# Loading all tokens first and moving batch 1's first Fourier stage ahead of the layers

## The edit

All tokens of both batches are loaded first, in eight pieces that hold both batches' columns side by side. Batch 1's stage a is no longer placed in the layers: 10 of its 16 chunks follow batch 0's stage a, and 6 follow batch 0's stage c; the last 6 are copied out by VectorE. Its results stay in on-chip memory and are stored to a_scratch behind the loads of layer 1's weights. Stage c of batch 0 has a place on chip for all its chunks; of its 64 rows the first 12 (EARLY) are stored ahead of the first load of stage d, and the other 52 behind it and behind the second of six pieces of layer 1's weights. The pieces of b and of the filter are uneven, VectorE adds a chunk's two products one turn later, and three matmuls on zeros run ahead of stage a.

```diff
+X_PIECES = 8
+GAP1, GAP2 = 10, 6
+BC_PIECES = [(0, 2), (2, 4), (4, 8), (8, 12), (12, 16), (16, 20), (20, 24)]
+C_PIECES = [(0, 4), (4, 8), (8, 12), (12, 16), (16, 20), (20, 22), (22, 24)]
+EARLY = 12
...
-            for p in range(A_PIECES):
+            for p in range(X_PIECES):
                 load_x(p)
+            for p in range(A_CHUNKS // 2):
+                store_a(p)
             for p in range(2):
                 load_filt(p)
-            for p in range(A_PIECES):
-                if p >= 2:
-                    sp.wait_ge(a_stored[p % 2], 32)
-                store_a(p)
-            for s in range(2):
-                sp.wait_ge(a_stored[s], 64)
-            for p in range(BC_PIECES):
+            sp.wait_ge(a_stored, 32 * (A_CHUNKS // 2))
+            for p in range(2):
                 load_b(p)
-                if p >= 1 and p + 1 < BC_PIECES:
-                    load_filt(p + 1)
+            for p in range(2, len(BC_PIECES)):
+                load_b(p)
+                load_filt(p)
             load_w1(0)
-            for p in range(BC_PIECES):
-                store_c(p)
-            for s in range(2):
-                sp.wait_ge(c_stored[s], 96)
+            for p in range(len(C_PIECES)):
+                store_c_early(p)
+            sp.wait_ge(c0_stored, 32 * len(C_PIECES))
             load_d(0)
             load_w1(1)
+            store_c_rest()
+            sp.wait_ge(c_stored, 64)
             load_w1(2)
             load_d(1)
-            sp.wait_ge(prod_ready, BC_CHUNKS)
+            for u in range(3, W1_UNITS):
+                load_w1(u)
+            sp.wait_ge(a_evac, A_CHUNKS + GAP1)
+            store_a1(0, 2 * GAP1)
+            sp.wait_ge(late_evac, GAP2)
+            store_a1(2 * GAP1, NH)
+            sp.wait_ge(a1_stored, 64)
             for p in range(4):
                 load_w2(p)
             load_d(2)
...
             def evac_c(j):
-                if j < BC_CHUNKS and j % 2 == 0 and j >= 4:
-                    act.wait_ge(c_stored[j // 2 % 2], 32 * (j // 4))
...
             for j in range(BC_CHUNKS):
-                products(j)
+                direct(j)
+                if j:
+                    add(j - 1)
+                cross(j)
+            add(BC_CHUNKS - 1)
+            low_of_w1(0)
+            for a in range(A_CHUNKS + GAP1, 2 * A_CHUNKS):
+                late_evac_a(a)
...
+            pe.wait_ge(zeroed, 1)
+            for _ in range(3):
+                nc.tensor.matmul(acc[:, 0, :], idle_fg[:, 0:P], idle_fg[:, :], start=True, stop=True)
             pe.wait_ge(mats_loaded, 16)
-            for a in range(A_CHUNKS):
+            for a in range(A_CHUNKS + GAP1):
                 stage_a(a)
             for j in range(BC_CHUNKS + 2):
                 if j < BC_CHUNKS:
                     stage_b(j)
                 if j >= 2:
                     stage_c(j - 2)
+            for a in range(A_CHUNKS + GAP1, 2 * A_CHUNKS):
+                stage_a(a)
             for k in range(KD):
                 stage_d(0, k)
...
             def spectral(phase, f):
-                if (a := a_place(phase, f)) is not None:
-                    stage_a(a)
```

More of the change, by code:

```diff
@@ L29 @@
 BC_CHUNKS = K2 // 2
-A_PIECES = 4
-BC_PIECES = 6
+X_PIECES = 8
[3 more added lines that the diff above has]
+EARLY = 12
 TOKENS = BATCH * SEQ
@@ L84, in d_place, with piece_of @@
     return ((1, 0), 5) if t == 1 else ((2, t - 2), 8)
[L87 to L91, removed]
+def piece_of(j):
+    return [k0 <= 2 * j < k1 for k0, k1 in BC_PIECES].index(True)
 def b_place(phase, f):
@@ L152, in time_maps @@
     order = order.transpose(0, 2, 1).reshape(N2, -1)
-    i, h, n2 = np.meshgrid(np.arange(NH), np.arange(2), np.arange(M2), indexing="ij")
-    return order, token_at(h * NH + i, n2).reshape(-1)
+    n1, n2 = np.meshgrid(np.arange(M1), np.arange(M2), indexing="ij")
+    return order, token_at(n1, n2).reshape(-1)
 def spectral_mlp(nc, x_in, filt_in, sign_in, mats_in, w1_in, w2_in, out):
@@ L185, in spectral_mlp @@
         mats = at("mats", [4, P])
+        w1h_place = place[0]
         w1h = at("w1h", [W1_COLS], F32R)
@@ L209, in spectral_mlp @@
         w2_raw = at("w2_raw", [W2_COLS])
+        place[0] = w1h_place
+        a_fg = at("a_fg", [NH, DIM])
+        place[0] = w1h_place
+        fft_work = at("fft_work", [W1_COLS])
+        place[0] = w1_place
+        c_fg = at("c_fg", [W1_COLS])
         place[0] = w2_place
-        filt_fg = at("filt_fg", [2, K2, DIM])
-        a_fg = at("a_fg", [2, 8, DIM])
+        x_fg = at("x_fg", [NH, BATCH, DIM])
         place[0] = mlp_place
[L215 to L218, removed]
+        filt_fg = at("filt_fg", [2, 20, DIM])
         place[0] = bg_place
@@ L221, in spectral_mlp @@
         place[0] = bg_place
+        idle_fg = at("idle_fg", [TT])
+        place[0] = bg_place
         x1h, x1l = at("x1h", [KD, TT], F32R), at("x1l", [KD, TT], F32R)
-        place[0] = bg_place
-        x_bg, a_bg = at("x_bg", [2, 2, DIM]), at("a_bg", [2, 2, DIM])
         pre, acc, fft = psum("pre", 4), psum("acc", 2), psum("fft", 2)
@@ L233, in a_bank @@
         def a_bank(a):
-            return pre[:, a % 4, :] if a < A_CHUNKS else fft[:, a % 2, :]
+            late = a - A_CHUNKS - GAP1
+            return pre[:, a % 4, :] if late < 0 else pre[:, late % 3, :]
         def b_bank(j):
@@ L247, in a_out, with spare, filt_part @@
             if a < A_CHUNKS:
-                return a_fg[0:2 * SLOTS, a // 4 % 2, 2 * (a % 4):2 * (a % 4) + 2, :]
-            return a_bg[0:2 * SLOTS, a % 2, :, :]
+                return a_fg[0:2 * SLOTS, 2 * a:2 * a + 2, :]
+            i = 2 * (a - A_CHUNKS)
+            return x_fg[0:2 * SLOTS, i:i + 2, 0, :]
+        def spare(m, n):
+            at = m * FF1 + FF1 // 3 + n * TT
+            return fft_work[:, at:at + TT].rearrange("p (n c) -> p n c", n=2)
+        last_filt = fft_work[:, W1_COLS - 8 * DIM:W1_COLS].rearrange("p (f k c) -> p f k c", f=2, k=4)
+        def filt_part(k0, k1):
+            return filt_fg[:, :, k0:k1, :] if k0 < 20 else last_filt[:, :, k0 - 20:k1 - 20, :]
         def filt(j, f):
             if j < BC_CHUNKS:
-                return filt_fg[:, f, 2 * j:2 * j + 2, :]
+                return filt_part(2 * j, 2 * j + 2)[:, f, :, :]
             return filt_bg[:, j % 2, f, :, :]
@@ L259, in swap, with c_part, pair @@
         def swap(j):
-            return swap_fg[:, j % 2, :, :] if j < BC_CHUNKS else swap_bg[:, :, :]
+            return spare(*((0, 0), (0, 1), (2, 1))[j % 3]) if j < BC_CHUNKS else swap_bg[:, :, :]
         def prod(j):
-            return prod_fg[:, j % 3, :, :] if j < BC_CHUNKS else prod_bg[:, :, :]
+            return spare(*((1, 0), (1, 1), (2, 0))[j % 3]) if j < BC_CHUNKS else prod_bg[:, :, :]
+        c_main = c_fg[:, 0:4 * FF1].rearrange("p (m n) -> p m n", m=4)[:, :, FF1 // 3:FF1]
+        c_rest = c_fg[:, W1_COLS - 8 * DIM:W1_COLS]
+        def c_part(k0, k1):
+            if k0 < 16:
+                m, k = k0 // 4, k0 % 4
+                return c_main[:, m, k * DIM:(k + k1 - k0) * DIM].rearrange("p (k c) -> p k c", c=DIM)
+            return c_rest[:, (k0 - 16) * DIM:(k1 - 16) * DIM].rearrange("p (k c) -> p k c", c=DIM)
         def c_out(j):
-            if j < BC_CHUNKS:
-                return c_fg[:, j // 2 % 2, 2 * (j % 2):2 * (j % 2) + 2, :]
-            return c_bg[:, :, :]
+            return c_part(2 * j, 2 * j + 2) if j < BC_CHUNKS else c_bg[:, :, :]
+        def pair(ap):
+            return ap.rearrange("p (n c) -> p n c", n=2)
         def x_of(t):
@@ L276, in spectral_mlp @@
         mats_loaded, sign_loaded = sem("mats_loaded"), sem("sign_loaded")
[L277 to L283, removed]
+        zeroed = sem("zeroed")
+        x_loaded = [sem(f"x_loaded{p}") for p in range(X_PIECES)]
+        a_done, a_evac, late_evac = sem("a_done"), sem("a_evac"), sem("late_evac")
+        a_stored, a1_stored = sem("a_stored"), sem("a1_stored")
+        filt_loaded = [sem(f"filt_loaded{p}") for p in range(len(BC_PIECES))]
+        b_loaded = [sem(f"b_loaded{p}") for p in range(len(BC_PIECES))]
         fb_loaded = [sem(f"fb_loaded{s}") for s in range(2)]
@@ L289, in spectral_mlp @@
         c_done, c_evac = sem("c_done"), sem("c_evac")
-        c_stored = [sem(f"c_stored{s}") for s in range(2)]
-        cb_stored = sem("cb_stored")
+        c0_stored, c_stored, cb_stored = sem("c0_stored"), sem("c_stored"), sem("cb_stored")
         d_loaded, d_done = sem("d_loaded"), sem("d_done")
-        w1_loaded = [sem(f"w1_loaded{p}") for p in range(3)]
+        w1_loaded = [sem(f"w1_loaded{u}") for u in range(W1_UNITS)]
         w2_loaded = [sem(f"w2_loaded{p}") for p in range(4)]
@@ L303, in spectral_mlp @@
         out_ready, out_stored = sem("out_ready"), sem("out_stored")
-        slots = x_in.rearrange("g p w (b c) -> (g p w) b c", b=BATCH)
+        x_rows = x_in.rearrange("g p w (b c) -> (g p w) b c", b=BATCH).rearrange("(p s) b c -> p s b c", s=NH)
         def w1_parts(w, f0, f1):
```

(124 more changed lines are left out.)

## The computation

```python
X = np.fft.rfft(x, axis=1)                      # x: (2, 3008, 256)
Y = X * (filt_r + 1j * filt_i)[None, :, :]
x = np.fft.irfft(Y, n=3008, axis=1).reshape(6016, 256)
x = ((1 / (1 + np.exp(-(x @ w_gate)))) * (x @ w_val)) @ w_out     # 256 -> 1536 -> 256
h = x @ w_in                                                      # 256 -> 2048
return (h * (1 / (1 + np.exp(-1.702 * h)))) @ w_out2              # -> 256
```

## Baseline

| what | before |
|---|---|
| median of three runs (lowest, highest) | 1261.67 us (1260.82, 1262.95) |
| the profiled execution: its own time | 1263.69 us |
| its span | 1261.9 us |
| TensorE busy | 1213.0 us (96%) |
| VectorE, ScalarE busy | 695.2 us (55%), 322.1 us (26%) |
| mean granted TensorE clock | 0.98 |
| first matmul of stage a, b, d of batch 0 | 7.2, 40.3, 90.8 us |
| first matmul of the layers | 97.5 us |

### Profiler output for the unedited kernel

How to read it: one execution, slowest core, us unless ns; L and a number is a source line. 1 busy time by engine, 2 the same in 40 slices (tenths; PEclk the granted TensorE clock), 3 DMA queues, 4 the chain that set the end, 5 groups by cost and what they waited for, 6 DMA issues and landing times.

```text
span 1261.9 us, 13719 instructions
## 1 busy us (share of the span) xinstructions
PE 1213.0 (96%) x5352; PEld 987.4 (78%) x5352; DVE 695.2 (55%) x1160; ACT 322.1 (26%) x524; POOL 9.0 (1%) x16
## 2 busy tenths in 40 slices
PE   6559999999999999999999999999999999999998
PEld 2127888878877877888888898888888888889887
DVE  0445576635634665666664654654654664664665
ACT  3343142222222233233221221221221221221221
POOL 0000000000000000000000000000000000000000
PEclk8868999999999999999999999999999999999999
DMA  8955100020022023113100010000000000000000
GB/s 250 333 155 191 22 1 13 19 92 26 23 67 88 16 75 108 35 43 109 36 19 17 1 29 9 1 19 17 1 23 17 1 16 18 1 1 17 1 17 15
DMA packets 35328, 61.25 MB, mean 49 GB/s; under 512 B 3008, under 2 KB 22432, under 8 KB 34368
## 3 DMA queue, kind: packets, MB, share of 16 engines
q1 hardware_dynamic: 33312, 53.95, 14.2%
q0 software_dynamic: 1664, 6.16, 1.2%
q10 hardware_dynamic: 288, 0.27, 0.1%
HBM read 41.63 MB, written 18.74 MB: 48 GB/s over the span
## 4 chain that ended last, share of the span: by engine, by line
PE 94%; DMA 3%; SPq 2%; ACT 0%; DVE 0%; issue 0%; POOL 0%; DVEq 0%; ACTq 0%
PE pre L758 17%; PE pre L760 17%; PE pre L759 17%; PE acc L758 12%; PE acc L760 12%; PE acc L759 12%; PE fft L738 3%; PE fft L698 1%; DMA a_scratch<-a_fg 1%; DMA c_scratch<-c_fg 1%; PE pre L698 1%; PE fft L725 1%; PE fft L712 1%; SPq L326 1%; SPq L362 1%; DMA x_fg<-x_dram 1%
## 5 line engine op out<-in xcount | busy, mean ns | idle before, releaser
L646 DVE TENSOR_TENSOR gated<-sig,pre 128x512 f32<-128x512 f32 (+1 forms) x336 | 227.2, 676 | 428.7 <-PE pre L760 272.9
L536 ACT ACTIVATE sig<-pre 128x512 f32<-128x512 f32 (+1 forms) x336 | 197.7, 588 | 777.6 <-PE pre L760 768.3
L653 DVE TENSOR_TENSOR gl<-gated,gh 128x512 fp32r<-128x512 f32 (+1 forms) x336 | 229.0, 682 | 11.6
L758 PE MATMUL pre<-xh,w1h 128*128 128x512 f32 (+1 forms) x528 | 204.2, 387 | 1.4 <-DVE xl L629 1.4
L760 PE MATMUL pre<-xh,w1l 128*128 128x512 f32 (+1 forms) x528 | 203.9, 386 | 0.0
L759 PE MATMUL pre<-xl,w1h 128*128 128x512 f32 (+1 forms) x528 | 203.9, 386 | 0.0
L651 DVE CAST gh<-gated 128x512 fp32r<-128x512 f32 (+1 forms) x336 | 141.8, 422 | 35.4 <-DVE gated L646 1.4
L758 PE MATMUL acc<-gh,w2h 128*128 128x512 f32 (+1 forms) x384 | 150.5, 392 | 0.0
L760 PE MATMUL acc<-gh,w2l 128*128 128x512 f32 (+1 forms) x384 | 148.0, 385 | 0.0
L758 PE MATMUL pre<-yh,w2h 128*128 128x512 f32 (+1 forms) x384 | 148.0, 385 | 0.0
L759 PE MATMUL acc<-gl,w2h 128*128 128x512 f32 (+1 forms) x384 | 147.9, 385 | 0.0
(11 more groups left out here) (65 smaller groups left out, 905.8 us busy)
## 6 DMA issues: line engine op xcount, KB each, us to landing
w_raw<-w_dram SPq DMA_DIRECT2D x7, 1024.0 KB, 9.8
filt_fg<-filt_dram SPq DMA_DIRECT2D x6, 1024.0 KB, 13.3
filt_bg<-filt_dram SPq DMA_DIRECT2D x12, 512.0 KB, 4.0
out_dram<-y_sb POOLq DMA_DIRECT2D x10, 512.0 KB, 3.1
d_in<-c_scratch SPq DMA_DIRECT2D x12, 288.0 KB, 4.1
x_fg<-x_dram SPq DMA_DIRECT2D x4, 768.0 KB, 10.6
a_scratch<-a_fg SPq DMA_DIRECT2D x8, 384.0 KB, 5.8
b_fg<-a_scratch SPq DMA_DIRECT2D x6, 512.0 KB, 10.4
```

The source lines that it names most:

```text
L536: nc.scalar.activation(sig[:, n % 2, 0:w], pre[:, bank, 0:w], ACT.Sigmoid, scale=scale).then_inc(sig_ready, 1)
L646: nc.vector.tensor_tensor(gated[:, n % 2, 0:w], sig[:, n % 2, 0:w], pre[:, other, 0:w], ALU.mult).then_inc(gated_ready, 1)
L653: nc.vector.tensor_tensor(gl[:, n % RING, 0:w], gated[:, n % 2, 0:w], gh[:, n % RING, 0:w].bitcast(F32), ALU.subtract).then_inc(split_read ...
L758: nc.tensor.matmul(dst, wh, h, start=start, stop=False)
```

## Expected

TensorE never waits in the layers, so their start and the TensorE work behind it bound the time. 13.7 us less work plus a 15.5 us earlier start gave 29 us: 1232 us predicted, range 1224 to 1241 us.

## Measured

New time over old: 0.9817, so faster.

| what | before | after |
|---|---|---|
| median of four runs (lowest, highest) | 1262.31 us (1260.82, 1263.00) | 1238.98 us (1237.07, 1239.81) |
| ratio after to before, 95% interval | | 0.9817 [0.9804, 0.9829] |
| span of the profiled execution | 1261.9 us | 1238.0 us |
| first matmul of stage b, batch 0 | 40.3 us | 40.5 us |
| last copy of stage c, batch 0, begins | 80.14 us | 72.42 us |

The change saves 23.3 us, 1.8%. The last two rows split it: tile 1's stage d is a fixed place in TensorE's program, behind it nothing waits, and the span is that instant plus the rest. In the profiled executions 9.7 us were won ahead of it and 14.2 us behind it.

A forecast was written before the change was run, and what follows sets the result against it.

The forecast's parts named there:

- The layers lose 13.7 us of work: In the layers: batch 1's first stage, 16 chunks busy 16.3 us, goes; less 16 x 0.16 us overlap, 13.7 us gained.
- The middle stage ends its 8.9 us wait and runs at VectorE's pace of 2.20 us a chunk: Middle stage: 12 chunks at VectorE's pace need 26.4 us, the 8.9 us store wait goes; end near 67 us.
- The last store at 33 us and stage b at 37 us, 3 us earlier: Ahead of the middle stage: 6.3 MB of tokens take 25 us at 256 GB/s, stores queue behind; second stage 3 us earlier.
- From the last product to the first layer matmul 15 us: Before the layers: product and copy 1.7, store 2.5, load 4.5, last Fourier stage 3 to 5, split 1.4 us; start about 82.
- Behind the first layer matmul only the removed work counts: In the layers: TensorE never waits from 97.5 us, so only the start and the work behind it, 13.7 us less, count.
- the other side: First layer's weights: four units each 8 us late behind deferred rows, front gaining nothing, give 1280 us; chance of slower 0.03.

## Review

### Why the prediction was nearly right, and where it was off

The main cause of the 23.3 us is two things. Batch 1's first stage left the layers, where TensorE had no gap: with 16 matmuls of its size put back there, and nothing else, the kernel took 1253.86 us instead of 1238.98, and the time from tile 1's stage d (a fixed place in TensorE's program behind which nothing waits) to the end went from 1127.5 to 1141.8 us, which is the kernel before's. And the middle stage no longer waits for its stores: with that one wait put back the kernel took 9.5 us more, and tile 1's stage d, which the change had moved from 120.2 to 110.5 us, was back at 119.6 us.

- *The layers lose 13.7 us of work.* Right, slightly small: 14.2 us. The busy sum of 16.3 us was too much, because modelled ends overlap the next matmul; taking 16 x 0.16 us off was the right step.
- *The middle stage ends its 8.9 us wait and runs at VectorE's pace of 2.20 us a chunk.* The first half is right. The stage took 31.9 us from the first matmul of stage b to its last copy, against 39.9 us before, and with the wait put back that gain was lost. The second half is not: the pace was 2.37 us, the chain of waits goes round through TensorE, ScalarE and VectorE, of which VectorE has 0.69 of 4.74 us for two chunks, and VectorE itself waits 0.66 us for ScalarE in every second chunk. The forecast came close in part by luck: 12 chunks of 2.20 us are 26.4 us, but it allowed 30 us (37 to 67 us) without saying for what, and up to the last product the stage took 30.7 us (40.5 to 71.2 us).
- *The last store at 33 us and stage b at 37 us, 3 us earlier.* Wrong: the last store landed at 37.2 us and stage b started at 40.5 us, 0.2 us later than before. The step that failed was the load of the tokens: 25 us at the 256 GB/s of the first 20 us, or less by longer runs. The rate stayed at 255 GB/s (6 to 30 us), and the last tokens landed only at 29.4 us; the stores behind them took 7.8 us, about the 8 us of the forecast. Two effects cancelled. With batch 1's tokens and its first stage left out, stage b started at 29.2 us: the new way of loading and storing ahead of it is worth 11.1 us, and batch 1's share costs 11.3 us. No run parts the 11.1 us, but one wait that is gone is of the same kind as the middle stage's: in the kernel before ScalarE's copies of stage a stood for 5.9 us until a store freed a place. All in all batch 1's first stage ahead of the layers costs 8.7 us and saves 14.2 us.
- *From the last product to the first layer matmul 15 us.* The parts that the prediction named add up to 13.1 to 15.1 us, and it took 12.6 us (71.2 to 83.8). That paid for most of the late start: the store of 12 rows took 1.6 us instead of 2.5, and stage d, the last Fourier stage, 2.9 us at the upper clock where it had taken 5.4 us. The clock was luck: in a kernel with the same program up to there stage d took 5.4 us. The layers started at 83.8 us, 1.8 us later than forecast.
- *Behind the first layer matmul only the removed work counts.* This was the other failed step. It took the kernel before, where TensorE never waited from 97.5 us on, to hold for the kernel after. There TensorE waits 3.8 us for the weights of layer 1: 2.8 us for the third of their six units, which is asked for only when the deferred rows have landed, since it goes into their place, and 1.0 us for the second, which is now split into high and low parts only behind the first chunk. Then it runs about eight matmuls at 0.43 instead of 0.23 us, as the kernel before did at the layers' start. From the first layer matmul to tile 1's stage d the kernel before took 22.7 us and the kernel after 26.7 us: of the 13.7 us by which the layers start earlier (97.5 to 83.8 us), 4.0 us were given back. The prediction had named this way, late weights behind deferred rows, only as the price of the other side.

So the gain was 23.9 us in the profiled executions (23.3 us by the medians) instead of 29: 1.8 us too much ahead of the layers, 4.0 us behind their start, and 0.5 us the other way. The time lay inside the forecast range of 1224 to 1241 us, near its upper end. That the third unit's arrival, and not the start of the layers, sets the pace of the first layer chunks was shown twice: a kernel with the same program so far started its layers 4.3 us later, at a lower clock, and was only 1.2 us behind at tile 1's stage d; and holding the clock ahead of the layers with added matmuls left the time where it was (1239.06 against 1238.98 us). Storing all rows ahead takes the third unit's wait away, but the layers started 4.0 us later (87.8 us), 2.3 us by the later load and 1.7 us by stage d at a lower clock, and the kernel took 1241.03 us.

### What to carry to other kernels

Pick a fixed instruction behind the last wait and split every span there: here the rest behind it agreed to 0.1 us in all kernels with the same work, so that each run told apart what happened ahead of it. An earlier start is worth only as much as the next thing in the same queue allows; ask, for each transfer that a change moves back, what stands behind it and whose place it frees. Two large effects of one change can cancel where the profile shows no move at all: stage b's start moved by 0.2 us, and two changes of 11 us were in it.

### What the runs showed of the hardware

Loads of the tokens into 96 partitions moved about 250 GB/s with the DMA engines fully busy, in runs of 1 KB (249 GB/s from 2 to 12 us of the kernel before) and of 8 KB (255 GB/s from 6 to 30 us of the kernel after) alike, while the loads of stage b, of the filter and of the first weights into 128 partitions moved 374 GB/s. The windows view of the kernel after, tokens and then stage b:

```profile
6.00:30.00 24.00, 15.31 (x32) 4.40 (x31) 0.00 (x0) 8.38 (x17) 0.00 (x0) 1.00 1.01 255
40.00:60.00 20.00, 14.83 (x30) 5.03 (x30) 14.76 (x29) 13.35 (x23) 0.00 (x0) 1.00 1.02 374
```

The Trainium skill's page "SBUF — State Buffer", section "Door 1: The DMA port swizzle", says that partitions 0 to 63 reach only the 8 even ports of 16 and 64 to 127 the 8 odd ones. By that, two thirds of such a load share half of the ports; an estimate from its 436 GB/s is 218 / (2/3) = 327 GB/s, more than the 255 GB/s measured, so that the ports alone do not account for the rate. No run here varied the partitions of one load.

The granted clock differed between executions of the same instructions: 1.00 in 80 to 88 us of the kernel after, 0.58 in a kernel with the same program up to there. No rule for the falls comes out of these runs. With all rows stored ahead the clock fell at 72 us, after a pause of 1.6 us between pairs of float32 matmuls, and with TensorE kept busy in that kernel it fell behind stage d and a pause of 1.4 us; the kernel after kept 1.00 through pauses of 1.6 us (to 44.1 us) and 2.0 us (to 79.5 us) and through the same 1.4 us behind stage d. The Trainium skill's page "TensorE: Matmul & The Clock Gate", Part 1, says that how many matmuls run at the lower clock varies between runs of one kernel. These traces agree: stage d's 24 matmuls took 2.87 us in one execution and 5.36 us in another.
